# Both ends of layer one: tile 0's queries first, five d_ff steps collected by pairs, and an expert's transposes moved inside the last step

## The chip, the cores and the metric

The kernel runs on one core of a Trainium2 chip. The metric is the device time of one execution in microseconds (us). The five engines of the core are TensorE (PE in the rows; PEld is its weight load), VectorE (DVE), ScalarE (ACT), GpSimd (POOL) and SyncE (SP), which here issues nearly all transfers. Each engine works through its own instructions in order, and they meet by semaphores only.

## The reference

Three layers in a row, all in float32:

```python
# 1 linear attention: batch 4, 8 heads, 576 tokens, head size 64
q_s = exp(q - max(q, axis=-1)); q_s /= sum(q_s, axis=-1) + 1e-9
k_s = exp(k - max(k, axis=2));  k_s /= sum(k_s, axis=2) + 1e-9     # axis 2: tokens
kv  = einsum('bhsd,bhse->bhde', k_s, v)
x   = einsum('bhsd,bhde->bhse', q_s, kv)            # then rows of 2304 x 512
# 2 layer one: d_model 512, d_ff 1536
x = (sigmoid(x @ w_gate) * (x @ w_val)) @ w_out
# 3 layer two: 8 experts, d_ff 1024, capacity 576
e = argmax(x @ w_route); p = softmax(x @ w_route)[e]
rows of expert e, in token order: out = p * (relu(row @ w1[e]) @ w2[e])
```

## The kernel before, in words

**Numbers.** Where a product feeds layer one or an expert, each operand is split in two parts, hi (ScalarE copies, rounded) and lo (a subtraction), and the product is three matmuls: hi hi, lo hi, hi lo (L1084 to L1086). Weights are split on the chip in pieces of 128x1024: hi by ScalarE (L676), lo by VectorE for the gate weights (L875) and by GpSimd for value and output weights (L563).

**Attention** goes by batch b and pair p of heads (four pairs). Keys and queries lie as 96 rows by 6 tokens. The parts have letters: A and B (the maximum of the keys over tokens: per-partition maximum, transpose on TensorE, maximum, spread), E and K (exponentials), Q (the queries' sums and scaling), C (keys by values, gives `kv_bd`), D0 and D1 (transposes of the queries to `q_T`). X is the product `q_T` by `kv_bd`, one for each pair, which gives 128 of the 512 rows of x (transposed), split to `x_hi` and `x_lo`. Of batch 0 all is done first, in the order of one list, `FIRST_ATTENTION`, the same on all engines; the other batches are spread over the steps of layer one's tiles by a table.

**Layer one** has six tiles (u) of 384 tokens. A tile has twelve steps (f) of 128 columns of d_ff: gate product (bank `gate_ps`), sigmoid on ScalarE (L710), value product (`val_ps`), their product on VectorE (L965, counted by `gated`), split to `h_hi` (ScalarE L713) and `h_lo` (GpSimd L553), and two steps later the output product (L1155 to L1157) into three banks `acc_ps`. In tile 0 each engine splits the next weight pieces behind its part of a step (`pieces_at`). Thus ScalarE's order there is sigmoid, `h_hi`, pieces, sigmoid and so on.

**Routing** of a tile (logits on VectorE, ranks on TensorE) runs in the next tile, and ends with GpSimd scattering a list entry for each token into `slot_table` (L522).

**Experts.** The first one is known early; its rows are gathered inside the last tile. After that tile's last value product come eight groups of three transposes (`turn_rows`, L1215, alternating between two banks, two groups and then a wait for VectorE's `xd_lo`), the last two output products, then 16 units of the hidden product (`hidden`) and five chunks of the result (`result`). The ranks of the last tile are summed behind f = 0 of chunk 0 and the counts behind f = 6; from the counts VectorE makes the list of the other experts. GpSimd scatters the last tile's entries, waits for them, fetches the next expert's list of slots from `slot_table` (L593) and gathers its rows (L528, six transfers); the transposes of these rows stand between the matmuls of the last chunk. SyncE issues the expert's weights as soon as the list of experts is known.

Of the kernel before, what the change touches and what calls it, by code (L numbers as in the profile page):

```python
# [19 lines left out]
def linear_attention_moe_moe(nc, q, k, v, w_gate, w_val, w_out, w_route, w1, w2, out, capacity):  # L20
# [14 lines left out]
    TILES = N // T  # L35
    KC = D // P
# [24 lines left out]
    with ExitStack() as ctx:  # L61
# [24 lines left out]
        with ExitStack() as raw2:  # L86
            w1_raw = sb("w1_raw", [P, PIECES2, KC, WP2], F32, raw2)
            pad = sb("pad_s0", [P, FREE + WP * KC * WP2], F32, raw2)
            w2_raw = sb("w2_raw", [P, FC2, D], F32, raw2)
        w1_lo = sb("w1_lo", [P, PIECES2, KC, WP2], F32R)  # L90
# [27 lines left out]
        with ExitStack() as kqv:  # L118
            k_buf = sb("k_buf", [G, 2, J, DH], F32, kqv)
            q_buf = sb("q_buf", [G, 2, J, 2, DH], F32, kqv)  # L120
            v_buf = sb("v_buf", [G, 2, J, DH + 1], F32, kqv)
        xd_hi = sb("xd_hi", [P, KC, SLOTS], F32R)
        pad = sb("pad_kqv", [P, 3 * 2 * J * DH + 2 * J * (DH + 1) - KC * SLOTS])

        with ExitStack() as first_v:
            v1_buf = sb("v1_buf", [G, 2, J, DH + 1], F32, first_v)
            v2_buf = sb("v2_buf", [G, 2, J, DH + 1], F32, first_v)
# [6 lines left out]
        with ExitStack() as first_kq:  # L134
            k2_buf = sb("k2_buf", [G, 2, J, DH], F32, first_kq)
            k3_buf = sb("k3_buf", [G, 2, J, DH], F32, first_kq)
            q2_buf = sb("q2_buf", [G, J, 2, DH], F32, first_kq)
            q3_buf = sb("q3_buf", [G, J, 2, DH], F32, first_kq)
            v3_buf = sb("v3_buf", [G, 2, J, DH + 1], F32, first_kq)
        wr_all = sb("wr_all", [P, E, D])  # L140
        with ExitStack() as first_k:
            k1_buf = sb("k1_buf", [G, 2, J, DH], F32, first_k)
# [8 lines left out]
        kv_den = sb("kv_den", [P, 2])  # L151
        q_stat = sb("q_stat", [G, PAIRS, 2 * J])
# [26 lines left out]
        spare = sb("spare", [1, 1], U32)  # L179
# [20 lines left out]
        def bank(name):  # L200
# [18 lines left out]
        q_normed, q_turned, qT_ready = sem("q_normed"), sem("q_turned"), sem("qT_ready")  # L219
        raw_loaded = [sem(f"raw_loaded{i}") for i in range(3 * WP)]  # L220
# [23 lines left out]
        POOL_CONSTS, DVE_CONSTS = 8, 13  # L244

        FIRST_ATTENTION = [("pre", 0), ("A", 0), ("E", 0), ("pre", 1), ("A", 1), ("E", 1), ("B", 0), ("B", 1),
# [8 lines left out]
        ATTENTION = {}  # L255
        for p_ in range(PAIRS):
            for at_, kinds_ in enumerate((("kmax",), ("A",), ("qmax",), ("B",), ("E", "K"), ("Q",), ("C",), (), ("D0",), ("D1",))):
                place_ = 2 + 8 * p_ + at_
                ATTENTION.setdefault((place_ // 3, place_ % 3), []).extend((kind_, p_) for kind_ in kinds_)
# [9 lines left out]
        FIRST_GATHER = (8, 0)  # L269
        FIRST_SPLITS = {(3, 2): ("w1", 0), (4, 2): ("w2", 0), (5, 2): ("w1", 1), (6, 2): ("w2", 1),  # L270
# [23 lines left out]
        SPLIT_AFTER = {("K", 3): 0, ("C", 2): 1, ("C", 3): 2, ("D1", 3): 3, ("X", 3): 4}  # L294
# [16 lines left out]
        def k_of(b, p):  # L311
            return ((k_buf, k1_buf, k2_buf, k3_buf)[p] if b == 0 else k_buf)[:, :, :, :]

        def q_of(b, p):
            return (q2_buf, q3_buf)[p - 2][:, :, :, :] if b == 0 and p >= 2 else q_buf[:, p % 2]

        def v_of(b, p):
            return ((v_buf, v1_buf, v2_buf, v3_buf)[p] if b == 0 else v_buf)[:, :, :, :]

        def bank_of(kind, b, p):  # L320

            if b:
                return misc_ps if kind in ("A", "D0") else attn_ps
            even = {"A": misc_ps, "B": gate_ps, "C": val_ps, "D0": acc_ps[0], "D1": acc_ps[1]}
            odd = {"A": misc_ps, "B": gate_ps, "C": attn_ps, "D0": acc_ps[2], "D1": rank_ps}
            return (odd if p % 2 else even).get(kind)

        def x_bank(u, c):
            if u == 0:
                return misc_ps if c % 2 else attn_ps  # L330
# [11 lines left out]
        def runs(b):  # L342

            return [((T * u + lo - S * b) // J, (T * u + hi - S * b) // J, at, u)
                    for u in range(TILES) for bb, lo, hi, at in parts(u) if bb == b]

        def read_by(b):

            return (S * (b + 1) - 1) // T

# [4 lines left out]
        def _(sp):  # L355
            k_src = k.rearrange("b h (g j) d -> (b h) g (j d)", j=J)
            q_src = q.rearrange("b h (g j) d -> (b h) g j d", j=J)
# [3 lines left out]
            def load_k(b, p):  # L361

                n = PAIRS * b + p
                if b:

                    sp.wait_ge(kv_summed, 1 if n == PAIRS else n)
# [3 lines left out]
            def load_q(b, p):  # L370

                n = PAIRS * b + p
                if b:
                    sp.wait_ge(q_turned, 2 * (p + 1) if b == 1 and p < 2 else 2 * (n - 1))
# [944 lines left out]
```

## Time and profile before

| what | value |
|---|---|
| median of 3 runs | 763.17 us (762.61 to 764.96) |
| profiled execution, its own time | 764.7 us |
| its span | 763.1 us |
| PE busy | 725.1 us (95%), 4292 matmul records |
| DVE, ACT, POOL busy | 381.3, 297.8, 268.1 us (50%, 39%, 35%) |
| chain that ended last | PE 87%, DVE 4%, DMA 2%, issue 2%, ACT 2% |
| mean granted clock of TensorE | 0.994 |

TensorE is the engine to look at: it is idle in 38 us of the span, and most of that lies in the first 37 us and at one place near 585 us. A row of a timeline has start, duration, engine, line, operation, output and inputs, shapes and count, and in brackets the idle time before it and what ended that. Matmul records last longer than the distance between their starts, since they are pipelined; what one costs is the distance. After each transfer stands in the views how long it took from issue to landing.

### The profile page before, as it was taken

To read this page: it belongs to the slowest core of one execution; us is meant where nothing else is said; L and a number is where in the kernel's file an instruction comes from. 1 tells how busy PE (TensorE), PEld (TensorE's weight loads), DVE (VectorE), ACT (ScalarE), POOL (GpSimd) and SP (SyncE) were. 2 spreads that over 40 slices of the span, in tenths; PEclk is the share of its full clock that TensorE was granted. 3 is DMA by queue.
4 is the path that set the end of the run, shared out by engine and by line. 5 is a ranking of instruction groups with operands and counts; after the bars stand their busy time and mean duration, and the time that the engine had idled before them with its cause. 6 is when DMAs were issued, how large, how long until landed. Compare 5 with 4: busy or idle time off the path is not lost.

```text
span 763.1 us, 11443 instructions
## 1 busy us (share of the span) xinstructions
PE 725.1 (95%) x4292; PEld 655.2 (86%) x4292; DVE 381.3 (50%) x849; ACT 297.8 (39%) x511; POOL 268.1 (35%) x240
## 2 busy tenths in 40 slices
PE   1899999999999999999999999998997999999996
PEld 1698899999899988998999989997985997988984
DVE  7754533553485745674365328623952442433532
ACT  2675643113343464454421231433533333433432
POOL 4575741221332432332322122351554442241202
PEclk9999999999999999999999999999998999999999
DMA  9992199800111212111100011340105542351231
GB/s 213 267 292 49 43 124 156 230 2 1 42 46 49 48 33 56 47 49 31 43 0 1 1 42 56 110 118 2 42 1 154 192 130 99 117 172 72 100 124 48
DMA packets 87989, 64.94 MB, mean 85 GB/s; under 512 B 47364, under 2 KB 77576, under 8 KB 87816
## 3 DMA queue, kind: packets, MB, share of 16 engines
q1 hardware_dynamic: 83592, 54.85, 29.9%
q0 software_dynamic: 4352, 9.49, 4.0%
q8 instruction: 29, 0.48, 0.3%
q14 instruction: 16, 0.13, 0.1%
HBM read 49.32 MB, written 15.00 MB: 84 GB/s over the span
## 4 chain that ended last, share of the span: by engine, by line
PE 87%; DVE 4%; DMA 2%; issue 2%; ACT 2%; POOL 1%; SPq 0%; POOLq 0%; DVEq 0%; ACTq 0%
PE val_ps L1084 9%; PE val_ps L1086 9%; PE val_ps L1085 9%; PE gate_ps L1084 9%; PE gate_ps L1086 8%; PE gate_ps L1085 8%; PE acc_ps L1155 7%; PE acc_ps L1157 7%; PE acc_ps L1156 7%; PE acc_ps L1254 3%; PE acc_ps L1253 3%; PE acc_ps L1252 3%; PE attn_ps L1113 1%; PE misc_ps L1131 1%; DVE k_part L832 1%
## 5 line engine op out<-in xcount | busy, mean ns | idle before, releaser
L553 POOL TENSOR_TENSOR h_lo<-h_act,h_hi 128x384 fp32r<-128x384 f32 x72 | 82.5, 1146 | 259.1 <-ACT h_hi L713 259.1
L713 ACT ACTIVATE h_hi<-h_act 128x384 fp32r<-128x384 f32 x72 | 37.8, 525 | 230.0 <-DVE h_act L965 230.0
L965 DVE TENSOR_TENSOR h_act<-val_ps,h_act 128x384 f32<-128x384 f32 x72 | 40.0, 555 | 167.6 <-PE val_ps L1086 167.4
L898 DVE SCALAR_TENSOR_TENSOR product_buf<-row_buf,wr_all 128x512 bf16<-128x512 f32 x144 | 120.9, 881 | 0.6 <-ACT row_buf L685 0.5
L1084 PE MATMUL gate_ps<-x_hi,wg_hi 128*128 128x384 f32 x288 | 98.5, 342 | 0.5 <-ACT h_act L710 0.5
L1084 PE MATMUL val_ps<-x_hi,wv_hi 128*128 128x384 f32 x288 | 98.6, 342 | 0.0
L1086 PE MATMUL val_ps<-x_hi,wv_lo 128*128 128x384 f32 x288 | 96.8, 336 | 0.0
L1085 PE MATMUL val_ps<-x_lo,wv_hi 128*128 128x384 f32 x288 | 96.6, 335 | 0.0
L1086 PE MATMUL gate_ps<-x_hi,wg_lo 128*128 128x384 f32 x288 | 96.6, 335 | 0.0
L1085 PE MATMUL gate_ps<-x_lo,wg_hi 128*128 128x384 f32 x288 | 96.4, 335 | 0.0
L1155 PE MATMUL acc_ps<-wo_hi,h_hi 128*128 128x512 f32 x216 | 88.8, 411 | 0.0
L1157 PE MATMUL acc_ps<-wo_hi,h_lo 128*128 128x512 f32 x216 | 85.3, 395 | 0.0
L1156 PE MATMUL acc_ps<-wo_lo,h_hi 128*128 128x512 f32 x216 | 85.2, 394 | 0.0
L975 DVE TENSOR_TENSOR w_lo<-w_raw,w_hi 128x1024 fp32r<-128x1024 f32 x36 | 44.5, 1237 | 79.2 <-ACT w_hi L723 78.9
L1084 PEld LDWEIGHTS val_ps<-x_hi,wv_hi 128*128 128x128 f32 x288 | 54.1, 188 | 2.4
L1084 PEld LDWEIGHTS gate_ps<-x_hi,wg_hi 128*128 128x128 f32 x288 | 54.2, 188 | 2.1 <-issue 1.1
L1085 PEld LDWEIGHTS val_ps<-x_lo,wv_hi 128*128 128x128 f32 x288 | 54.1, 188 | 1.9
L1085 PEld LDWEIGHTS gate_ps<-x_lo,wg_hi 128*128 128x128 f32 x288 | 54.1, 188 | 0.4 <-issue 0.2
L1086 PEld LDWEIGHTS gate_ps<-x_hi,wg_lo 128*128 128x128 f32 x288 | 54.1, 188 | 0.0
L1086 PEld LDWEIGHTS val_ps<-x_hi,wv_lo 128*128 128x128 f32 x288 | 54.0, 188 | 0.0
L608 POOL DMA_INDIRECT out_rows<-y_row,out_slots x20 | 22.6, 1131 | 87.2 <-ACT y_row L759 50.9
L710 ACT ACTIVATE h_act<-gate_ps 128x384 f32<-128x384 f32 x72 | 35.4, 491 | 40.5 <-PE gate_ps L1086 40.2
(187 smaller groups left out, 1498.8 us busy)
## 6 DMA issues: line engine op xcount, KB each, us to landing
w_raw<-in_moe_w SPq DMA_DIRECT2D x36, 512.0 KB, 6.2
k_buf<-in_k SPq DMA_DIRECT2D x16, 288.0 KB, 3.2
q_buf<-in_q SPq DMA_DIRECT2D x32, 144.0 KB, 3.7
v_buf<-in_v SPq DMA_DIRECT2D x32, 144.0 KB, 3.6
moe_rows<-row_buf SPq DMA_DIRECT2D x18, 256.0 KB, 2.2
out_rows<-zeros SPq DMA_DIRECT2D x1, 4608.0 KB, 23.4
wg_raw<-in_moe_w_gate SPq DMA_DIRECT2D x6, 512.0 KB, 8.3
wv_raw<-in_moe_w_val SPq DMA_DIRECT2D x6, 512.0 KB, 7.0
```

The lines of the kernel that those rows point to most:

```text
L553: pool.tensor_tensor(h_lo[:, s, :], h_act[:, s, :], h_hi[:, s, :].bitcast(F32), ALU.subtract).then_inc(h_lo_set, 1)
L710: act.activation(h_act[:, s, :], gate_ps[:, 0:T], ACT.Sigmoid).then_inc(gate_opened, 1)
L713: act.activation(h_hi[:, s, :], h_act[:, s, :], ACT.Copy).then_inc(h_hi_set, 1)
L898: dve.scalar_tensor_tensor(out=product_buf[:, x % 2, :], in0=row_buf[:, g, :], scalar=1.0, in1=wr_all[:, e, :], op0=ALU.mult, op1=ALU.mult ...
L965: dve.tensor_tensor(h_act[:, s, :], val_ps[:, 0:T], h_act[:, s, :], ALU.mult).then_inc(gated, 1)
L975: dve.tensor_tensor(lo, raw, hi.bitcast(F32), ALU.subtract).then_inc(w1_lo_set if kind == "w1" else w2_lo_set, 1)
L1084: pe.matmul(ps, whi, xhi, start=n == 0, stop=False)
L1085: pe.matmul(ps, whi, xlo, start=False, stop=False)
L1086: mm = pe.matmul(ps, wlo, xhi, start=False, stop=last)
L1155: pe.matmul(ps, h_hi[:, s, tokens], wo_hi[:, f, :], start=f == 0, stop=False)
L1156: pe.matmul(ps, h_hi[:, s, tokens], wo_lo[:, f, :], start=False, stop=False)
L1157: pe.matmul(ps, h_lo[:, s, tokens], wo_hi[:, f, :], start=False, stop=f == FC - 1).then_inc(out_summed, 1)
```

## The change

**Opening.** Queries of batch 0 are laid out anew: the first 384 tokens of the batch (tile 0) as 128 rows by 3 tokens (`q_main`), the other 192 as 96 rows by 2 (`q_rest`), whose work is put off into tile 0's steps (kinds Rmax, Rexp, Rsum, R). The maximum of the keys starts with an elementwise maximum of halves and three transposes. Each engine has an order of its own. The first five products of layer one (gate 0, 1, 2 and value 0, 1) are collected pair by pair: as soon as one pair of heads has its `x_lo`, its three matmuls of each product are run, into five banks. `kv_bd` of batch 0 is written by ScalarE. Buffers of batch 0 lie where later weight pieces go, those of batch 1 have places of their own, so that their loads wait for less; the loads are in a new order.

**Last tile.** Three groups of the first expert's transposes stand ahead of the last value product, with three banks, one behind output product 10, and four between the first units; output product 11 stands behind unit 0. The ranks are summed behind f = 3 of chunk 0, the counts behind f = 0 of chunk 1.

**Lists of slots.** SyncE fetches them in place of GpSimd, for the next expert ahead of its w1 weights, which therefore are issued behind the wait for the scatters.

```diff
+        FIRST_DVE = order("H0 M0 A0 H1 M1 B0 A1 Q0 B1 H2 M2 C0 Q1 A2 B2 H3 C1 Q2 A3 X0 M3 W0 B3 C2 Q3 X1 C3 W2 X2 X3")
+        FIRST_PE = order("A0 B0 A1 B1 C0 D0 A2 B2 C1 X0 A3 D1 C2 B3 X1 D2 U0.0 U2.0 C3 U0.1 U2.1 X2 D3 U1.0 U3.0 U1.1 U3.1 "
+                         "U0.2 U1.2 U2.2 U3.2 X3 U4.0 U4.1 U4.2 U0.3 U1.3 U2.3 U3.3 U4.3")
+        OPENING = [("gate", 0, gate_ps), ("val", 0, val_ps), ("gate", 1, acc_ps[0]), ("val", 1, acc_ps[1]), ("gate", 2, acc_ps[2])]
...
-            load_k(0, 0), load_q(0, 0), load_k(0, 1), load_q(0, 1), load_k(0, 2), load_q(0, 2), load_v(0, 0)
-            load_k(0, 3), load_q(0, 3), load_v(0, 1), load_piece(0), load_piece(1)
-            load_v(0, 2), load_piece(2), load_v(0, 3), load_piece(3)
+            load_k(0, 0), load_q(0, 0), load_k(0, 1), load_q(0, 1), load_v(0, 0), load_piece(0)
+            load_k(0, 2), load_q(0, 2), load_v(0, 1), load_piece(1), load_k(0, 3), load_q(0, 3), load_v(0, 2), load_v(0, 3)
+            for n in range(2, 5):
+                load_piece(n)
+            load_rest_of_first()
+            load_k(1, 0), load_q(1, 0), load_piece(5), load_piece(6), load_v(1, 0), load_k(1, 1), load_q(1, 1), load_v(1, 1)
+            for n in range(7, 12):
+                load_piece(n)
...
+            def opening(n, c):
+                kind, f, ps = OPENING[n]
+                hi, lo, lo_set, done = (wg_hi, wg_lo, wg_lo_set, gate_summed) if kind == "gate" else (wv_hi, wv_lo, wv_lo_set, val_summed)
+                pe.wait_ge(x_lo_set, c + 1)
+                pe.wait_ge(lo_set, m + 1)
+                pe.matmul(ps[:, 0:T], hi[:, m, c, cols], x_hi[:, c, :], start=c == 0, stop=False)
+                pe.matmul(ps[:, 0:T], hi[:, m, c, cols], x_lo[:, c, :], start=False, stop=False)
+                mm = pe.matmul(ps[:, 0:T], lo[:, m, c, cols], x_hi[:, c, :], start=False, stop=c == KC - 1)
...
                         if u:
                             pe.wait_ge(row_copied, TC * (u - 1) + g + 1)
+                        else:
+                            pe.wait_ge(gate_opened, 3)
+                            pe.wait_ge(gated, 2)
...
+                if u == LAST and (f, m) == FIRST_TURNS:
+                    for k in range(TURNED_AHEAD):
+                        turn_rows(FIRST, k)
...
+            output(LAST, FC - 2)
+            for k in range(TURNED_AHEAD, KC):
+                turn_rows(FIRST, k)
+            unit(FIRST, 0)
+            output(LAST, FC - 1)
+            for k in range(1, UNITS):
+                unit(FIRST, k)
+                if k <= TURNS - KC:
+                    turn_rows(FIRST, KC + k - 1)
+            result(0, 0, lambda f: rank_sums(LAST) if f == 3 else None)
+            result(0, 1, lambda f: counts() if f == 0 else None)
...
             e1 = sp.value_load(expert_list[0:1, 1:2], min_val=0, max_val=E - 1)
+            for h in range(2):
+                sp.wait_ge(scattered[h], 16 * TC * (TILES // 2))
+            fetch_slots(e1)
             sp.wait_ge(h1_summed, UNITS)
...
                 e = pool.value_load(expert_list[0:1, bass.ds(i + 1, 1)], min_val=0, max_val=E - 1)
-                pool.wait_ge(filled, 16)
-                fetch_slots(e)
```

What it does to the order of the instructions, at three places. First TensorE at the end of the opening. Before (L1131 is X, L1084 to L1086 the three matmuls of a product):

```order
L1131 MATMUL attn_ps<-q_T,kv_bd 128x384 [waits kv_ready,qT_ready]
L1131 MATMUL misc_ps<-q_T,kv_bd 128x384 [waits kv_ready,qT_ready,k_maxed]
L1131 MATMUL attn_ps<-q_T,kv_bd 128x384 [waits kv_ready,qT_ready,x_lo_set]
L1131 MATMUL misc_ps<-q_T,kv_bd 128x384 [waits kv_ready,qT_ready,x_lo_set]
L1084 MATMUL gate_ps<-x_hi,wg_hi 128x384 [waits x_lo_set,wg_lo_set]
L1085 MATMUL gate_ps<-x_lo,wg_hi 128x384
L1086 MATMUL gate_ps<-x_hi,wg_lo 128x384
```

The same place now (L1303 is X, L1290 the queries' transposes, L1274 is C, L1315 to L1317 a pair's part of one of the five products):

```order
L1315 MATMUL gate_ps<-x_hi,wg_hi 128x384 [waits wg_lo_set,x_lo_set]
L1316 MATMUL gate_ps<-x_lo,wg_hi 128x384
L1317 MATMUL gate_ps<-x_hi,wg_lo 128x384
L1315 MATMUL acc_ps0<-x_hi,wg_hi 128x384 [waits wg_lo_set,x_lo_set]
L1316 MATMUL acc_ps0<-x_lo,wg_hi 128x384
L1317 MATMUL acc_ps0<-x_hi,wg_lo 128x384
L1303 MATMUL attn_ps<-q_T,kv_bd 128x384 [waits kv_ready,qT_ready,x_lo_set]
L1290 MATMUL rank_ps<-ident,q_main 128x128 [waits q_normed,qT_ready]
L1290 MATMUL rank_ps<-ident,q_main 128x128 x2
L1315 MATMUL val_ps<-x_hi,wv_hi 128x384 [waits wv_lo_set,x_lo_set]
L1316 MATMUL val_ps<-x_lo,wv_hi 128x384
L1317 MATMUL val_ps<-x_hi,wv_lo 128x384
```

The first products no longer stand behind all four X, but between them, and each goes to a bank of its own.

Second, ScalarE from the last `x_hi` of tile 0 to the third sigmoid, now (L790 `x_hi`, L801 a weight piece, L835 sigmoid, L838 `h_hi`; before, the same row of instructions stands there, with L671, L676, L710 and L713):

```order
L790 ACTIVATE x_hi<-attn_ps 128x384 [waits x_summed]
L801 ACTIVATE wo_hi<-wo_raw 128x1024 [waits raw_loaded4]
L835 ACT_TABLE_LOAD
L835 ACTIVATE h_act<-gate_ps 128x384 [waits gate_summed]
L838 ACTIVATE h_hi<-h_act 128x384 [waits gated]
L801 ACTIVATE wg_hi<-wg_raw 128x1024 [waits raw_loaded5]
L801 ACTIVATE wv_hi<-wv_raw 128x1024 [waits raw_loaded6]
L835 ACTIVATE h_act<-acc_ps 128x384 [waits gate_summed]
L838 ACTIVATE h_hi<-h_act 128x384 [waits gated]
L801 ACTIVATE wo_hi<-wo_raw 128x1024 [waits raw_loaded7]
L835 ACTIVATE h_act<-acc_ps 128x384 [waits gate_summed]
```

What moved is the banks: the second and third sigmoid read `acc_ps`, which the first output product overwrites.

Third, SyncE between the list of experts and the w1 weights of the second expert. Before (L475 and L476 read the list, L444 issues weights):

```order
L475 TENSOR_LOAD n_more [waits list_ready]
L475 ISA x2
L476 TENSOR_LOAD expert_list
L476 ISA x2
L444 ISA [waits h1_summed]
L444 DMA w_raw<-in_moe_w 128x4x256
```

And now (L531 fetches the slots, L523 issues weights):

```order
L562 TENSOR_LOAD n_more [waits list_ready]
L562 ISA x2
L563 TENSOR_LOAD expert_list
L563 ISA x2
L531 ISA [waits scattered1,scattered0]
L531 DMA in_slots<-slot_table 96x3x2
L531 ISA
L531 DMA in_slots<-slot_table 96x3x2
L523 ISA [waits h1_summed]
```

Two transfers and a wait for the scatters have come in ahead of the weights.

## Rows read from the trace of the kernel before

**Rows 1.** Who waited for whom, TensorE: us in total, times, longest.
```profile
PE misc_ps L1102 <- DVE k_part L832: 15.5, 7, 5.5
PE attn_ps L1215 <- DMA xr_buf<-moe_rows,in_slots: 5.4, 1, 5.4
PE attn_ps L1215 <- DVE xd_lo L981: 2.4, 2, 1.6
```
**Rows 2.** Busy time by stretch: stretch and length, engines, granted clock, DMA share, GB/s.
```profile
0.00:37.01 37.01, 17.90 (x137) 12.81 (x137) 29.19 (x61) 17.01 (x32) 19.38 (x23) 1.00 1.07 242
...
526.51:535.80 9.29, 6.91 (x43) 5.51 (x42) 4.41 (x10) 4.48 (x11) 1.00 (x1) 1.00 0.00 0
...
584.90:590.33 5.43, 0.01 (x2) 0.01 (x1) 0.00 (x0) 0.00 (x0) 4.21 (x5) 0.68 0.45 122
590.33:594.29 3.96, 3.96 (x15) 3.04 (x16) 0.92 (x2) 0.82 (x2) 3.05 (x4) 0.57 0.57 197
```
**Rows 3.** The X product, L1131: duration ns least, median, most; first and last start.
```profile
L1131 PE MATMUL rank_ps<-q_T,kv_bd x28: 326/341/515, 117.8 to 452.1; 128*128 128x192 f32 x16, 128*128 128x384 f32 x12
L1131 PE MATMUL attn_ps<-q_T,kv_bd x4: 847/926/1009, 32.0 to 35.7; 128*128 128x384 f32 x4
```
**Rows 4.** Timeline of the opening.
```profile
8.86 0.95 DVE L836 TENSOR_REDUCE q_stat<-q_buf 96x12 f32<-96x768 f32 x1 [0.58 <-DMA q_buf<-in_q]
```
**Rows 5.** Timeline of TensorE in tile 0's first steps.
```profile
38.00 0.33 PE L1084 MATMUL gate_ps<-x_hi,wg_hi 128*128 128x384 f32 x1
...
38.52 0.33 PE L1084 MATMUL gate_ps<-x_hi,wg_hi 128*128 128x384 f32 x1
...
48.60 0.39 PE L1155 MATMUL acc_ps<-wo_hi,h_hi 128*128 128x512 f32 x1
...
50.70 0.34 PE L1084 MATMUL val_ps<-x_hi,wv_hi 128*128 128x384 f32 x1
...
58.04 0.41 PE L1121 MATMUL misc_ps<-ident,q_buf 96*128 96x96 f32 x3
58.24 0.42 PE L1084 MATMUL val_ps<-x_hi,wv_hi 128*128 128x384 f32 x1
```
**Rows 6.** Timeline of ScalarE there.
```profile
39.13 1.28 ACT L710 ACT_TABLE_LOAD   x1
40.43 0.49 ACT L710 ACTIVATE h_act<-gate_ps 128x384 f32<-128x384 f32 x1
42.50 0.52 ACT L713 ACTIVATE h_hi<-h_act 128x384 fp32r<-128x384 f32 x1 [1.58 <-DVE h_act L965]
42.93 1.04 ACT L676 ACTIVATE wg_hi<-wg_raw 128x1024 fp32r<-128x1024 f32 x1
```
**Rows 7.** Timeline of VectorE there.
```profile
41.90 0.56 DVE L965 TENSOR_TENSOR h_act<-val_ps,h_act 128x384 f32<-128x384 f32 x1 [3.15 <-PE val_ps L1086]
44.00 1.23 DVE L875 TENSOR_TENSOR wg_lo<-wg_raw,wg_hi 128x1024 fp32r<-128x1024 f32 x1
```
**Rows 8.** Transfers of the whole run: KB each, median us to landing.
```profile
slot_table<-entry,slot POOLq DMA_INDIRECT x18, 3.8
in_slots<-slot_table POOLq DMA_DIRECT2D x6, 2.2 KB, 2.6
in_slots<-slot_table SPq DMA_DIRECT2D x2, 2.2 KB, 1.8
```
**Rows 9.** The chain of waits, 560 to 596 us: start, duration, what.
```profile
569.51 5.08 DMA slot_table<-entry,slot
...
577.11 5.63 DMA in_slots<-slot_table
...
583.58 2.03 POOL xr_buf L528
```
**Rows 10.** Timeline around the list of experts.
```profile
569.81 0.14 DVE L1038 TENSOR_SCALAR n_more<-t_sum 1x1 int32<-1x1 f32 x1
...
571.25 27.41 SPq L444 DMA_DIRECT2D w_raw<-in_moe_w  x8
```

More of the change, by code:

```diff
@@ L340, in parts, with runs, is_first, turn_bank @@
             return ends
-        def runs(b):
-            return [((T * u + lo - S * b) // J, (T * u + hi - S * b) // J, at, u)
-                    for u in range(TILES) for bb, lo, hi, at in parts(u) if bb == b]
+        def runs(b, m):
+            step, groups, first = (QJ, P, S * b) if m == 0 else (RJ, G, S * b + T)
+            ends = []
+            for lo in range(0, groups, T // 2 // step):
+                token = first + step * lo
+                at, u, hi = token % (2 * T), token // T, min(lo + T // 2 // step, groups)
+                if ends and ends[-1][2] + step * (lo - ends[-1][0]) == at:
+                    ends[-1] = (ends[-1][0], hi, ends[-1][2], u)
+                else:
+                    ends.append((lo, hi, at, u))
+            return ends
         def read_by(b):
             return (S * (b + 1) - 1) // T
+        def is_first(t):
+            return isinstance(t, int)
+        def turn_bank(t, k):
+            return (turn_ps + (rank_ps,))[k % 3] if is_first(t) else turn_ps[k % 2]
         block = ctx.enter_context(nc.Block())
@@ L487, in _ @@
                 e = sp.value_load(expert_list[0:1, bass.ds(i + 2, 1)], min_val=0, max_val=E - 1)
+                for h in range(2):
+                    sp.wait_ge(gathered[h], 16 * GH * i + 32 * GH)
+                fetch_slots(e)
                 sp.wait_ge(h1_summed, UNITS * i + 2 * UNITS)
@@ L533, in site @@
                 if u in ATTENDED:
[L534 removed]
+                    for kind, p in attention(u).get((f, m), []):
                         attend(ATTENDED[u], kind, p)
@@ L1115, in attend, with turn @@
                     mm.then_inc(kv_summed, 1)
[L1116 to L1118 removed]
+                if kind in ("D", "D0", "D1"):
+                    m = 1 if kind == "D1" else 0
+                    take(bank, qT_ready, turned(b, p, m))
                     pe.wait_ge(q_normed, n + 1)
[L1120 to L1122 removed]
+                    turn(bank, q_of(b, p)[0:G, QJ:QJ + RJ] if m else q_of(b, p)[:, 0:QJ], q_turned)
+                if kind == "R":
+                    take(rank_ps, rest_ready, p + 1)
+                    pe.wait_ge(rest_normed, 1)
+                    turn(rank_ps, q_rest[:, p], rest_turned)
+            def turn(bank, rows, done):
+                groups, steps = rows.shape[0], rows.shape[1]
+                for j in range(steps):
+                    mm = pe.transpose(bank[:, groups * j:groups * (j + 1)], rows[:, j].rearrange("g h d -> g (h d)"), ident[0:groups, 0:groups])
+                mm.then_inc(done, 1)
             def x_of(u, c):
```

462 lines of the change are left out of this document (289 added, 173 removed), and 4 rows, old and new, of the table FIRST_ATTENTION.

## The prediction

> **What bounds the kernel now.** I read the page first: TensorE is busy for 725.1 of 763.1 us, and the chain that ended last is TensorE for 87%. So only time in which TensorE waits, or runs slowly, can be won. The list of waits says where: 15.5 us for the key maxima of the first attention, 5.4 us once for the gathered rows of the second expert, 2.4 us in two waits at the end of layer one [rows 1]. The table by stretch gives the rest [rows 2]. The first product of layer one starts at 37.01; until then TensorE is busy 17.9 us. From 526.51 to 535.80 it works 6.91 of 9.29 us. From 584.90 to 590.33 it stands, and in the 3.96 us behind that its granted clock is 0.57 of full, between its two levels of 1.2 and 2.4 GHz.
>
> **The last tile: 2.8 us.** The two waits of 2.4 us [rows 1] stand at the start of each second pair of transposes: two banks, and VectorE's `xd_lo` of the pair before. Now three groups run ahead of the last value product, where only the gathered rows are needed, which came long before; by the end of output product 10 (2.1 us: 48.60 to 50.70 [rows 5]) the copies of the first groups are made. The fourth group may lag by some tenths behind `xd_lo` of the second, but unit 0 starts on the parts that are there. The stretch holds 9.29 us; without the two waits and the slow transposes behind them 6.5 remain. I take 2.8; bounds 1.5 (a wait is left at unit 0, or at unit 3 behind ScalarE, which must copy the rows of layer one first) and 3.0.
>
> **The second expert: 7.1 us.** The chain that ends the 5.43 us stand [rows 9, 10]: the list of experts is ready at 569.95, SyncE issues the expert's weights from 571.25 on, the last scatter (569.51) takes 5.08 us, the list of slots 5.63 (its like take 3.8 and 2.6 in the median, and 1.8 by SyncE where nothing else is under way [rows 8]), then GpSimd starts the gather at 583.58, and the third of its transfers lands at the end of the stand [rows 2], 6.75 us on. In the changed order the scatters start 2.8 us earlier with all the rest, at 566.7 for the last; counts stand two f later (1.4 us), so SyncE has its list at about 569.8. The weights now stand behind the scatters' wait, so the scatter lands without them: 566.7 + 3.8 = 570.5. Two issues and 1.8 us: 572.8. GpSimd 0.8 later, and 6.75: 580.3. TensorE wants these rows at 584.90 - 2.8 = 582.1. So the 5.43 us go, and with them the slow clock: 3.96 x 0.43 = 1.7. Sum 7.1. Late next are the weights themselves: issued at some 571.6 instead of 571.25, wanted at about 586 instead of 595; 14 us are left for what now has 24, and in the transfers [rows 8, 10] I see nothing that takes 14. Bounds: 7.1 and, with 5.08 for the scatter and 5.63 for the slots again, 585.4, that is 3.3 us of stand and up to 1.1 of clock: 2.7. I take the upper end, since the scatter and the list now run without the 2 MB of weights.
>
> The Trainium skill (DMA: Bandwidth & Descriptors, Issuing engines are not separate DMA queues) says that transfers end up on the same 16 engines whoever issues them, and interleave. By that rule SyncE as the issuer wins nothing by itself; what wins is that the list now goes ahead of the weights. In the sum nothing changes, but it gives the third rival below its chance.
>
> In the experts' loop SyncE's fetch now stands behind four w2 pieces, and w1 behind the fetch; GpSimd gathers only after the places of the results, and TensorE waits nowhere there now ([rows 1] has the one stand of 5.4). I cost it at nothing; if the fetch made w1 late, it would show as a stand at the first unit of an expert.
>
> **The opening: 3.4 us.** Loads first. Queries of 1.18 MB in all have landed at 8.86 [rows 4]; the pace over the opening is 242 GB/s [rows 2]. The last keys and queries now lie at 3.6 MB, since two weight pieces went ahead and a third of the queries away: 2.4 + 3.6/0.242 = 17.3, and a good microsecond to land: 18.5. (Before it was 2.7 MB.) On that I lay the engines' new orders with their rows (a maximum 0.95 for 96x768 [rows 4] and half for 128x384, X 1.3 at the slow pace and 0.65 at the fast one [rows 3], two records each): first `x_lo` at 20.6, first parts of the five products at 24.3, from there on TensorE never waits. Left to do at 24.3 are 20 parts of 0.52 us (38.00 to 38.52 [rows 5]), C 1.6, two X and D3: gate 0 would be complete at 36.7; some 5 us of this run at half pace, as all matmuls before 37.6 do now, which gives 1.6 more at most. I take 37.5, with 35.5 and 41 as bounds.
>
> Then a wait comes in. The first output product takes `acc_ps`, in which gates 1 and 2 and value 1 lie, so it waits for the third sigmoid. ScalarE and VectorE need for that, from 37.5: sigmoid 0.5, `gated` 0.6, `h_hi` 0.45, `wg_hi` 1.0, VectorE's `wg_lo` 1.3 and the new maximum over `q_rest` (0.95 x 1024/768 = 1.3), second `gated` 0.6, `h_hi` 0.5, `wo_hi` 1.0, sigmoid 0.5 [rows 6, 7]: 7.75, so 45.3. TensorE has ended its parts and value product 2 at 37.5 + 2.1 + 2.1 = 41.7 and stands 3.6 us. Before, the same work was done at 50.70 [rows 5] (value 2 and output 0 have changed places and cost the same). Gain 5.4. Against it stand ten single transposes that now come later: A and B of batch 1, and the eight of `q_rest`; three cost 0.2 [rows 5], so 1.1 with the switches. The stand may lower the clock: 5.4 us of it cost 1.7, 1.6 us some 0.4; between them, 0.9. Net 5.4 - 1.1 - 0.9 = 3.4. Bounds: 0 (gate 0 complete at 41) and 8 (VectorE or ScalarE quicker, no stand).
>
> At that place ScalarE also loads its table for the sigmoid. The row shows 1.28 us, and the sigmoid starting right behind it, 39.13 to 40.43 [rows 6]. The Trainium skill (ScalarE: Activation LUTs, What ACT_TABLE_LOAD costs) adds 1.38 us of drain to each switch. By that rule the output product would start at 46.7 and the sum be 1.4 less; by the trace, nothing is added. The trace disagrees with the rule here, so the sum goes by 1.28.
>
> In tile 0 the put-off work of `q_rest` (an exponential, two GpSimd operations, four copies) stands beside steps of 6.26 us; ScalarE's fullest step grows to about 8, and has the next gate product to hide behind. Cost nothing; if the cover fails, up to 2 us.
>
> **The sum.** 2.8 + 7.1 + 3.4 = 13.3. The profiled execution took 764.7 us (span 763.1 and 1.6 around it), so 751.4; it lies 1.5 above the median of the runs, 763.17. Predicted: 749.9, said as 750.
>
> **The rivals.**
> - No stand at the first output product: ScalarE's chain is shorter than 4.2 us. For it: the sequence now has much idle in it. Against: the weight copies stand in its order, and `wg_lo` and the new maximum ahead of `gated`. It gives 3.6 + 0.9 more: 745.5. Chance 0.17.
> - The opening wins little: attention's chain on VectorE, or loads, hold gate 0 back to 41 or later. For it: VectorE is busy 29.2 of the first 37 us [rows 2]. 753.5. Chance 0.18.
> - The gather is late still: list and gather meet the w1 weights, as the skill's rule has it, 5.6 us for a list. 2.7 in place of 7.1: 754.4. Chance 0.10.
> - Slower than before: the wait for the third sigmoid stands behind `wo_hi` of piece 7, and that behind its load, ahead of which 22 transfers of small rows now stand between pieces 4 and 7, where there were none. I expect it to land at 42; each microsecond after 44 costs one. The gain of 13.3 is gone when it lands at 57. Chance 0.03: 766.
> - The forecast: chance 0.52, own range 747.5 to 752.5.
>
> Together: range 744.5 to 756.5. Runs of this kernel can't tell 0.3% (2.3 us) from no change. Faster by more than that 0.94, same 0.03, slower 0.03.
>
> **What would show it.** In the changed profile: gate 0 of tile 0 complete near 37.5; the first output product near 45.3, and behind it a granted clock that is or isn't full; no wait of 1.6 at the last tile's transposes; slots landed near 572.8 and no stand of TensorE at the second expert's transposes, at about 13 us less than now. A list that takes over 5 us, or a stand at the first unit of the second expert, would make the middle term wrong; a first part of the five products after 28 the last.

## The result: 5.3 us faster, where 13.3 were forecast

The changed kernel takes 758.55 us in the median of seven runs (757.08 to 761.95), beside 763.85 for the kernel before on the same chip: a ratio of 0.9924, 95% interval 0.9904 to 0.9944. Timed once more beside the experiments it was 758.72 and 0.994 (0.9918 to 0.9962). The forecast was 750 with a range of 744.5 to 756.5. The direction was right, but the time lies above the range: the gain is less than half of what was forecast.

There are two profiled executions of the changed kernel, with spans of 760.4 and 755.8 us (761.95 and 757.37 in all; the first is 3.4 above the median of its runs, the second 1.3 below). The waits of TensorE in the first, in the form of [rows 1]:

```profile
PE misc_ps L1262 <- DVE k_half L966: 5.9, 2, 4.9
PE acc_ps L1345 <- ACT h_act L835: 5.2, 1, 5.2
PE misc_ps L1262 <- DVE k_part L970: 2.8, 5, 1.7
PE attn_ps L1419 <- DMA xr_buf<-moe_rows,in_slots: 2.0, 1, 2.0
PE rank_ps L1303 <- ACT q_T L782: 1.3, 1, 1.3
PE rank_ps L1290 <- ACT q_T L782: 1.3, 1, 1.3
...
PE attn_ps L1419 <- DVE xd_lo L1138: 0.3, 2, 0.2
```

A stand is a stretch in which TensorE does nothing. The waits on `xd_lo` of [rows 1], 2.4 us at the end of layer one, are gone (the 0.3 in the list stand at 645 and 699 us, among the experts), and the stand at the gathered rows is down from 5.4 to 2.0. New are 5.2 us at the first output product and, in tile 0 behind the opening, waits on `q_T` and all but 0.2 us of those on `k_part`. In the experts' loop TensorE waits for nothing but these 0.3 us, and at no expert's first unit, as forecast.

To see where a gain is made and where it is given back, I compare the start of the same instruction in two traces. ScalarE's activations `h_act<-gate_ps` serve for it, since there is one for each step. The table holds the start in the trace before, and by how much each other trace is ahead of it at that point (us; the last column is the span, and "unit 14" is the last one of the first expert that reads `gate_ps`):

```
                        tile 0,    tile 1,    tile 5,    unit 14   span
                        step 4     step 0     step 11
before (start)           63.18     126.90     522.51     559.85    763.1
the change, 1st trace    +3.35      -3.97      -3.43      -0.98     +2.7
the change, 2nd trace    +6.08      -1.17      -0.56      +1.90     +7.3
end edits alone (e1)     +0.02      +0.03      -0.09      +2.37     +7.5
tile 0 mended (e2)       +5.08      +3.11      +3.71      +6.17    +11.5
opening mended (e3)      +8.26      -2.15      -1.57      +0.89     +6.0
both mended (e4)         +9.20      +3.92      +4.47      +6.90    +12.3
pieces later (e5)       +10.36      +9.62     +10.22     +12.66    +16.4
```

In e3, e4 and e5 ScalarE copies weight pieces ahead of this sigmoid of step 4, so the first column makes them look slower than TensorE was: by the start of TensorE's first matmul behind that gate product (62.91 before) e3 is 9.9 us ahead and e5 11.1, the change 3.3 and e2 5.0.

The line of the first trace holds the whole result. The opening wins 3.35 us by step 4 of tile 0, and 6.08 in the other trace; 4.5 were forecast there. By tile 1 that is turned into a loss of 3.97: tile 0 gives back 7.3 us, 7.25 in the second trace. The last tile then wins 2.5 and the second expert 3.7 (5.4 in the second trace).

What tile 0 gives back stands in TensorE's timeline as idle time in brackets, with what ended it (columns: start, duration, engine and line, operation):

```profile
46.12 0.77 PE L1345 MATMUL acc_ps<-wo_hi,h_hi 128*128 128x512 f32 x1 [5.24 <-ACT h_act L835]
...
68.78 0.27 PE L1262 MATMUL misc_ps<-ident,k_part 96*128 96x96 f32 x1 [1.65 <-DVE k_part L970]
...
79.85 0.38 PE L1290 MATMUL rank_ps<-ident,q_rest 96*128 96x96 f32 x2 [1.28 <-ACT q_T L782]
...
85.99 0.27 PE L1262 MATMUL misc_ps<-ident,k_part 96*128 96x96 f32 x1 [0.32 <-DVE k_part L970]
...
101.06 0.28 PE L1262 MATMUL misc_ps<-ident,k_part 96*128 96x96 f32 x1 [0.43 <-DVE k_part L970]
...
121.68 0.92 PE L1303 MATMUL rank_ps<-q_T,kv_bd 128*128 128x192 f32 x4 [1.34 <-ACT q_T L782]
```

Behind the first row, five waits: 1.65 + 1.28 + 0.32 + 0.43 + 1.34 = 5.0 us. The trace before has 0.8 in the same steps. For the three larger ones the timelines show what stood in the way. The first: VectorE sums `q_rest` ahead of the key maxima that TensorE wants.

```profile
64.08 1.22 DVE L1017 TENSOR_REDUCE rest_stat<-q_rest 96x16 f32<-96x1024 f32 x1 [0.40 <-ACT q_rest L768]
...
67.13 1.51 DVE L970 TENSOR_REDUCE k_part<-k_second 96x128 f32<-96x768 f32 x1
```

The second: a copy of `q_rest` out of `rank_ps` stands on ScalarE behind a sigmoid, a table load and two exponentials, 79.48 instead of 76.3. The last: the fourth pair's second group of queries lies in `rank_ps`, the bank that tile 1's first X product takes.

### The profile page after: what moved, and what is told of

It is laid out like the page before. It is cut to its first block, busy times and chain, and to the rows that moved or that the text cites. A ratio compares the mean times of both kernels' runs of the same rounds, so it can differ in the third digit from the quotient of the medians.

```text
span 760.4 us, 11534 instructions
## 1 busy us (share of the span) xinstructions
PE 726.7 (96%) x4284; PEld 655.7 (86%) x4284; DVE 369.5 (49%) x847; ACT 293.5 (39%) x492; POOL 261.3 (34%) x240
## 4 chain that ended last, share of the span: by engine, by line
PE 85%; DMA 3%; SPq 3%; DVE 2%; ACT 2%; issue 2%; POOL 2%; DVEq 0%; ACTq 0%; POOLq 0%
PE val_ps L1243 9%; PE val_ps L1245 8%; PE val_ps L1244 8%; PE gate_ps L1243 8%; PE gate_ps L1245 8%; PE gate_ps L1244 8%; PE acc_ps L1345 7%; PE acc_ps L1347 7%; PE acc_ps L1346 7%; PE acc_ps L1464 3%; PE acc_ps L1463 3%; PE acc_ps L1465 3%; PE attn_ps L1274 1%; DVE k_part L970 1%; SPq L446 1%
## 5 line engine op out<-in xcount | busy, mean ns | idle before, releaser
L660 POOL TENSOR_TENSOR h_lo<-h_act,h_hi 128x384 fp32r<-128x384 f32 x72 | 85.7, 1190 | 263.2 <-ACT h_hi L838 263.2
L838 ACT ACTIVATE h_hi<-h_act 128x384 fp32r<-128x384 f32 x72 | 37.8, 525 | 224.6 <-DVE h_act L1122 224.5
L1055 DVE SCALAR_TENSOR_TENSOR product_buf<-row_buf,wr_all 128x512 bf16<-128x512 f32 x144 | 116.4, 848 | 4.0 <-ACT row_buf L810 3.8
L1243 PE MATMUL val_ps<-x_hi,wv_hi 128*128 128x384 f32 x280 | 96.0, 343 | 0.0
L1243 PE MATMUL gate_ps<-x_hi,wg_hi 128*128 128x384 f32 x276 | 94.6, 343 | 0.0
L1245 PE MATMUL val_ps<-x_hi,wv_lo 128*128 128x384 f32 x280 | 94.2, 336 | 0.0
L1244 PE MATMUL val_ps<-x_lo,wv_hi 128*128 128x384 f32 x280 | 93.9, 335 | 0.0
L1245 PE MATMUL gate_ps<-x_hi,wg_lo 128*128 128x384 f32 x276 | 93.0, 337 | 0.0
L1244 PE MATMUL gate_ps<-x_lo,wg_hi 128*128 128x384 f32 x276 | 92.8, 336 | 0.0
L1243 PEld LDWEIGHTS gate_ps<-x_hi,wg_hi 128*128 128x128 f32 x276 | 52.3, 189 | 1.1
L835 ACT ACTIVATE h_act<-gate_ps 128x384 f32<-128x384 f32 x70 | 34.5, 492 | 46.7 <-PE gate_ps L1245 46.3
L1345 PEld LDWEIGHTS acc_ps<-wo_hi,h_hi 128*128 128x128 f32 x216 | 40.9, 189 | 13.3 <-issue 5.5
## 6 DMA issues: line engine op xcount, KB each, us to landing
out_rows<-zeros SPq DMA_DIRECT2D x1, 4608.0 KB, 24.3
```

The costliest lines, as they stand in the source:

```text
L660: pool.tensor_tensor(h_lo[:, s, :], h_act[:, s, :], h_hi[:, s, :].bitcast(F32), ALU.subtract).then_inc(h_lo_set, 1)
L835: act.activation(h_act[:, s, :], gate_bank(u, f)[:, 0:T], ACT.Sigmoid).then_inc(gate_opened, 1)
L838: act.activation(h_hi[:, s, :], h_act[:, s, :], ACT.Copy).then_inc(h_hi_set, 1)
L1055: dve.scalar_tensor_tensor(out=product_buf[:, x % 2, :], in0=row_buf[:, g, :], scalar=1.0, in1=wr_all[:, e, :], op0=ALU.mult, op1=ALU.mult ...
L1243: pe.matmul(ps, whi, xhi, start=n == 0, stop=False)
L1244: pe.matmul(ps, whi, xlo, start=False, stop=False)
```

## The experiments

**e1, the end edits alone.** The kernel before, with the diff's parts for the last tile (turns ahead, unit 0 ahead of output 11) and for the lists by SyncE:

```
+            for h in range(2):
+                sp.wait_ge(scattered[h], 16 * TC * (TILES // 2))
+            fetch_slots(e1)
             sp.wait_ge(h1_summed, UNITS)
...
-                        turn_rows(0, 2 * c), turn_rows(0, 2 * c + 1)
+            for k in range(TURNED_AHEAD, KC):
+                turn_rows(FIRST, k)
+            unit(FIRST, 0)
+            output(LAST, FC - 1)
```

> The kernel before with only the two edits at the end: turns of the first expert's rows interleaved with the last tile, and the lists of slots by SyncE ahead of the weights. Opening and tile 0 as before. In the change's profiled run the last tile gave 2.6 us and the second expert 3.7, because the gather still landed 2.0 us late. Theory A (the closing is worth what the sum said for it and the opening lost the rest; the profiled run of the change, 3.4 above its median, was an unlucky one at the gather): 8 to 10 us faster than before, 754 to 756, and no stand at the second expert's transposes, since here nothing shifts. Rival B (the gather always meets the w1 weights): 5.5 to 6.5 us faster, 757.5 to 758.5, with a stand of some 2 us and a slow clock behind it. Rival C (the two parts do not add, the closing gives less than 5): the opening would then be no loss.

Measured: 757.85 us beside 764.56, ratio 0.9935 (0.9906 to 0.9964), so 6.7 us faster by the medians and 5.0 by the ratio (2.6 to 7.2). The two differ because three of the twelve runs took 764.8 to 766.3 and the other nine 756.4 to 758.9; what sets the three apart is not shown. That is nearest to rival B: the stand at the gathered rows is there, 2.2 us, but the clock behind it is full in this trace. The last tile gives 2.46 (the table), the second expert 5.1. As far as these runs can tell, the edits at the end alone are worth as much as the whole change, so the opening and tile 0 together won nothing. Since nothing ahead of the end has moved, this trace can be laid on the forecast for the second expert (the chain of waits: start, duration, what):

```profile
567.42 4.04 DMA slot_table<-entry,slot
571.67 0.34 SPq L462
572.20 1.99 DMA in_slots<-slot_table
575.01 0.93 POOL xr_buf L554
576.25 0.92 POOL xr_buf L554
577.47 6.67 DMA xr_buf<-moe_rows,in_slots
```

Last scatter 567.4 (forecast 566.7), landed 571.5 (570.5), list landed 574.2 (572.8), gather issued 575.0 (573.6), third group landed 584.1 (580.3), wanted 582.0 (582.1). Up to the gather each step is off by a few tenths, 1.4 us in all; the gather itself takes 9.1 us from its first issue where I took 6.75.

**e2, tile 0 mended.** Three moves in the changed kernel:

```
-  (ATTENTION_0, 8 + 6 * p_ + at_)
+  (ATTENTION_0, 8 + 6 * p_ + at_ - (2 if at_ == 0 and p_ else 0))
-  ATTENTION_0.setdefault((place_ // 3, place_ % 3), []).append((kind_, p_))
+  here_ = ATTENTION_0.setdefault((place_ // 3, place_ % 3), [])
+  here_.insert(0 if kind_ == "R" else len(here_), (kind_, p_))
-            if b == 1 and kind == "D1":
+            if b == 1 and kind == "D1" and p < PAIRS - 1:
```

> The changed kernel with three small moves in tile 0: the key maxima of pairs 1 to 3 of batch 1 two places earlier on VectorE (ahead of the sum over q_rest), the copies of q_rest ahead of the exponentials on ScalarE, and the last transpose group of batch 1 in another bank than the first X product of tile 1. The trace of the change shows five new waits of TensorE in tile 0 (1.65, 1.28, 0.32, 0.43, 1.34: 5.0 us). Theory (those waits are order alone, each released by the instruction that was moved): all five go, 5 us faster than the changed kernel, 753.5. Rival (VectorE and ScalarE are short of time in these steps, so the waits move to another place): under 2 us faster, 757 or more, with new waits nearby.

Measured: 752.89 us, ratio to before 0.9853 (0.9835 to 0.9872), 5.7 to 5.8 less than the change. The theory holds for the three moves together; they were not run one by one. From step 4 to tile 1 it loses 2.0 us instead of 7.3. All five waits are gone, and one of 0.7 us at another place is new:

```profile
PE acc_ps L1346 <- ACT h_act L836: 4.4, 1, 4.4
...
PE misc_ps L1291 <- DVE k_max L979: 0.7, 1, 0.7
...
PE misc_ps L1263 <- DVE k_part L971: 0.4, 2, 0.2
```

It stands behind a weight split of VectorE (`wg_lo`, 66.02 to 68.11) that takes 2.09 us instead of 1.23 while GpSimd works beside it.

**e3, the opening mended.** Weight pieces 5 to 10 are split behind steps 2 and 3, and the maximum over `q_rest` moves from place 3 to place 8:

```
+            if f < 4:
+                return range(EARLY + 3 * (f - 2), EARLY + 3 * (f - 1)) if f >= 2 else range(0)
...
-((3, "Rmax", 0),
+((8, "Rmax", 0),
```

> The changed kernel with one thing moved in the opening of layer one: ScalarE, VectorE and GpSimd split weight pieces 5, 6, 7 behind step 2 and 8, 9, 10 behind step 3 (instead of 5, 6 behind step 0, 7 behind step 1, 8, 9 behind step 2, 10 behind step 3), and the maximum over q_rest stands behind step 2. Theory A (TensorE stands 5.2 us at the first output product because ScalarE has weight copies and a load to wait for ahead of the third sigmoid, and the slow clock behind it costs 2.8 more): the third sigmoid runs near 41, the stand is under 0.5 us, the clock is full; 7 to 8 us faster than the changed kernel, 751. Rival B (the work that was moved is late behind it: loads, wg_lo or wo_lo of the next pieces): the stand goes and comes back at gate 4 or output 2; 3 us faster or less. Rival C (the clock stays slow without the stand): 5.2 faster, 753.3.

Measured: 756.24 us, ratio 0.9889 (0.9873 to 0.9905), 2.3 less than the change. Rival B. Theory A's first half is right: the stand at the first output product is down to 0.27 us, the third sigmoid starts at 41.50 and step 4 is 8.26 us ahead. Then tile 0 gives back 10.4 by the table. The first wait on `k_part` has grown from 1.65 to 4.13 us, and VectorE's timeline has the larger part of the cause:

```profile
65.63 0.39 PE L1264 MATMUL misc_ps<-ident,k_part 96*128 96x96 f32 x1 [4.13 <-DVE k_part L972]
```
```profile
58.33 2.42 DVE L1009 TENSOR_SCALAR q_stat<-q_stat 128x10 f32<-128x10 f32 x1
```
```profile
58.34 2.38 POOL L672 TENSOR_TENSOR wo_lo<-wo_raw,wo_hi 128x1024 fp32r<-128x1024 f32 x1
```

An addition on 128x10 numbers, 0.17 us in the trace of the change, takes 2.42 and ends with GpSimd's operation on a weight piece. Besides, ScalarE's three piece copies now hold the sigmoid of step 4 and the exponential behind it: TensorE is past the gate product at 53.01, the sigmoid starts at 54.92.

**e4, both.**

> The changed kernel with the moves of the opening and of tile 0 together. If both theories hold and the parts are independent, the sum: 12 to 13 us faster than the changed kernel, 746. If the loads or ScalarE become the bound once both are gone, less than the sum of the two kernels timed beside it: 749 to 752.

Measured: 752.23 us, ratio 0.9854 (0.9831 to 0.9877). The two don't add: it is 0.7 less than tile 0 mended alone, just above the 749 to 752 expected if a new bound came in. Two waits of 1.07 and 1.88 us stand behind the same addition (57.39, 2.43 us) and behind a `wg_lo` of 2.07 that met GpSimd too; the granted clock is 0.61 from 67 to 71.

**e5, the pieces later.** Both mended, and the split of pieces 10 to 17 each a step later, so that GpSimd has no `wo_lo` beside the query sums of pair 0:

```
-            start = EARLY + (3 * f + 1) // 2
-            return range(...)
+            ends = (5, 5, 8, 10, 11, 13, 14, 16, 17, 18, 18, 18)
+            return range(ends[f - 1] if f else EARLY, ends[f])
```

> The kernel with both mended (opening and tile 0), and one more thing: the splits of weight pieces 10 to 17 each one step later (2 pieces instead of 3 behind step 3, none that VectorE shares behind step 4), so that GpSimd's wo_lo of piece 10 no longer stands beside the query sums of pair 0. In the trace with both mended VectorE's addition on q_stat took 2.43 us instead of 0.17 and ended only after GpSimd's subtraction of 2.37, and two waits of TensorE stood behind it and behind a wg_lo of 2.07 (1.07 and 1.88 us, then 5 us at a granted clock of 0.67). Theory (VectorE's operations on SBUF alone wait out GpSimd's): both waits go and with them the slow clock, 4.6 us less than with both mended, 747.6. Rival (ScalarE and VectorE have too much between steps 4 and 6 in any order, or a piece is late now): new waits of the same size, 751 to 753.

Measured: 746.73 us, ratio 0.9768 (0.975 to 0.9787), 5.5 less than e4 where 4.6 were expected. From step 4 of tile 0 to tile 1 TensorE now has no wait, and the table gives back 0.7 there (1.45 by TensorE's own starts). The edit moves eight pieces at once, so it does not tell what the addition alone is worth. The addition takes 0.96 us, from 56.23 to 57.19, and GpSimd's operation beside it ends at 57.15:

```profile
54.76 2.39 POOL L671 TENSOR_TENSOR wv_lo<-wv_raw,wv_hi 128x1024 fp32r<-128x1024 f32 x1
```
```profile
56.23 0.96 DVE L1008 TENSOR_SCALAR q_stat<-q_stat 128x10 f32<-128x10 f32 x1
```

A second timing (e11 below) gave 748.03. This kernel is faster than the changed one, and than the one before by 2.2 to 2.3%.

**e6, the w1 weights behind the gather.** In SyncE's code of e5:

```
             for j in range(PIECES2):
+                if j == 1:
+                    sp.wait_ge(gathered[0], 16 * GH * 2)
                 load_piece2(e1, "w1", j)
```

> The kernel with the pieces one step later, and one wait in SyncE: of the second expert's w1 weights only the first piece goes ahead, the other three and w2 wait for the first three gathered row groups. All profiles with the list on SyncE show the same stand of TensorE of 1.9 to 2.2 us at the gathered rows, and a granted clock near half behind it. Theory (the gather, whose third transfer lands 9.2 us behind its first issue, rides behind 2 MB of weights that were issued 1 us ahead of it): it lands 2 us or more earlier, stand and slow clock go, 3.5 us less than the kernel timed beside it, 744. Rival A (the weights are then late: a stand at the third or fifth unit of the expert): no gain or a loss of 1 to 3. Rival B (GpSimd's issue of six indirect transfers at 1.2 us each sets the time): the stand stays at 2.

Measured: 753.03 us, ratio 0.9857 (0.9837 to 0.9877), 6.3 more than e5. The theory's mechanism is right and its price isn't. The third group lands 3.66 us after its issue, where it took 6.73 in e5:

```profile
565.16 3.66 DMA xr_buf<-moe_rows,in_slots
```

But ScalarE splits the second w1 piece ahead of copying out a result, and waits for it; TensorE waits for the bank of that result, and its granted clock in the 4 us behind that is 0.54:

```profile
573.51 1.06 ACT L851 ACTIVATE w_hi<-w_raw 128x1024 fp32r<-128x1024 f32 x1 [8.77 <-DMA w_raw<-in_moe_w]
```
```profile
575.19 0.80 PE L1474 MATMUL acc_ps<-w_hi,hid 128*128 128x512 f32 x1 [6.15 <-ACT y_row L891]
```

So rival A in its effect, but at another place than it said: not a unit of the expert, but a result product ahead of it.

**e7, the lists by GpSimd again.** The diff's part on `fetch_slots` undone in e5.

> The kernel with the pieces one step later, and the lists of slots issued by GpSimd again as before the change, so that SyncE issues the weights without waiting for the scatters. Theory A (what won at the second expert beside the earlier scatters is that the list goes ahead of the weights): the list takes 4 to 6 us again instead of 2, and the stand grows from 2 to about 5: 3 to 4 us slower than the kernel timed beside it. Rival B (the weights only meet the gather instead of the list, the issuer does not matter): within 1 us.

Measured: 752.36 us, ratio 0.9847 (0.9828 to 0.9865), 5.6 more than e5 by the medians (3.2 by the two profiled executions). Theory A, which said 3 to 4: the stand is 4.85 us, and the chain of waits shows scatter and list nearly as they were before [rows 9]:

```profile
556.69 5.57 DMA slot_table<-entry,slot
564.78 4.94 DMA in_slots<-slot_table
573.08 3.08 DMA xr_buf<-moe_rows,in_slots
```

The same steps in e5:

```profile
557.12 3.60 DMA slot_table<-entry,slot
561.48 2.19 DMA in_slots<-slot_table
566.95 6.73 DMA xr_buf<-moe_rows,in_slots
```

The edit moves both the order and the issuer, and the rows tell them apart. The order: scatter and list take 10.5 us instead of 5.8. The issuer: from the landed scatter to the list's transfer GpSimd needs 2.5 us (562.26 to 564.78), as it did before (574.59 to 577.11), and SyncE 0.8 (560.72 to 561.48). The gather's third transfer wins some of that back, 3.1 us instead of 6.7: the weights were issued long before it.

**e8, the change once more.**

> The changed kernel as it is, once more, for a second profile on the same chip as the three others. Its first profiled run was 3.4 us above its median. Theory: the second profile shows the same waits (5.2 at the first output product, five in tile 0 of 5.0 in sum, 2.0 at the gathered rows), and the second expert's part about 1.5 us shorter than the first profile showed. Rival: one of the waits is what varies from run to run.

Measured: 758.72. The stands are alike (4.6 at the first output product, the same five in tile 0, 1.9 at the gathered rows), and the second expert is 1.7 us shorter than in the first trace. What differs there is the clock. By stretch, the stand and the 4 us behind it, first trace, then second:

```profile
585.42:587.40 1.98, 0.00 (x2) 0.00 (x1) 0.86 (x1) 1.63 (x2) 1.67 (x2) 1.00 0.96 257
587.40:591.38 3.98, 3.98 (x14) 2.85 (x15) 1.28 (x3) 0.82 (x2) 2.96 (x3) 0.57 0.57 215
```
```profile
582.50:584.40 1.90, 0.02 (x1) 0.00 (x1) 0.00 (x0) 0.90 (x1) 1.59 (x2) 1.00 0.97 252
584.40:588.40 4.00, 4.00 (x26) 3.19 (x27) 2.50 (x4) 1.86 (x5) 3.09 (x4) 1.00 0.44 161
```

Fifteen loads of weights in 4 us at 0.57, twenty-seven at full clock.

**e9, e10: part of w1 ahead of the list.** In e5, SyncE issues the first one (e9) or two (e10) of the four w1 pieces before it waits for the scatters; e11 is e5 again, beside them.

> The kernel with the pieces one step later; SyncE issues the first of the second expert's four w1 pieces before it waits for the scatters and fetches the list, the other three behind the list. Its trace shows the transfer engines idle from 560 to 562 while the scatters land, then a DMA share of 1.0 to 1.1 from 564 to 572, with the third gathered group landing at 573.7 (6.73 us for a transfer that took 3.66 where the weights were held back). Theory (the volume of weights issued behind the list sets when the rows land): 0.5 MB fewer behind the list, the rows 1 to 1.5 us earlier, the stand 2.0 down to 0.5 to 1, and 1 to 2 us less in all with the clock. Rival (the piece slows the last scatter and the list by as much): within 0.5 us.

> The same with two of the four w1 pieces ahead of the scatters' wait. Theory: the rows land 2 us earlier than with none ahead, if list and scatter are not slowed by more than 1 us; stand and slow clock go, 3 us less. Rival (as with all four ahead, where the scatter took 5.57 and the list 4.94): the list lands later by 2 us or more and the stand stays at 2 or grows: 0 to 2 us more.

> The kernel with the pieces one step later, once more, to compare the two others with on the same chip: 746.7, and a stand of 2.0 us at the gathered rows.

Measured: 747.03 with one ahead (ratio 0.9756, 0.973 to 0.9781), 749.79 with two (0.9804, 0.9781 to 0.9827), 748.03 with none (0.978, 0.9754 to 0.9805). One ahead is 1.0 less than e11 and 0.3 more than e5, which these runs can't tell from no change; its trace is the rival's. Two ahead cost 1.8: the rival, with a stand of 3.5. With one, scatter and list take 5.41 and 2.87 us (3.89 and 2.05 with none), the gather's third transfer 3.82 (5.99); the stand is 1.7 (1.4). What the gathered rows win, the list loses.

## Why the prediction was wrong, step by step

**The last tile, 2.8: right.** 2.45 in the first trace, 2.46 in the second and in e1. The waits on `xd_lo` of 2.4 us are gone there.

**The second expert, 7.1: the mechanism right in the main, the size not.** It gave 5.1 in e1, 5.3 in e2, 5.4 in the second trace, and 3.7 in the first. The list did win by going ahead of the weights (e7). That SyncE as the issuer wins nothing by itself was wrong: e7 shows 1.8 us for it, and the sum had it in silently, with two issues at half a microsecond in place of GpSimd's 2.5. The term that failed is the last: "GpSimd 0.8 later, and 6.75". The 6.75 us from first issue to third landing were read in a trace in which the weights had been under way for 12 us; in the new order 2 MB are issued right ahead of the gather, and it takes 9.1. I had said that slots and scatter run without the weights, and had not asked what then runs with them. This is half of the third rival, which stood at 0.10 with 2.7 in place of 7.1: the gather met the weights, the list did not (2.0 us, where the rival had 5.6). The measured value lies between. The clock term was half right: with a stand of 2 us it is 0 or 1.7, as the run falls.

**The opening, 3.4: near in size, in part by luck.** At step 4, where the forecast has 4.5 (3.4, and 1.1 of transposes that come later), the two traces are 3.35 and 6.08 ahead; with tile 0 mended, 3.11 are left at tile 1. The first `x_lo` starts at 20.7 (20.6 in the forecast), the first parts of the five products at 24.9 (24.3), and from there to gate 0 TensorE waits for 0.2 us only. Gate 0 was complete at 36.7 (37.5). The first sigmoid starts at 37.35 all the same, since ScalarE's table load ends only then; an error of 0.8 us and one of 0.7 cancel, which is luck. The third sigmoid ended at 45.9 where 45.3 was worked out, by the chain that was named, but with 1.07 us of waiting for the load of piece 7, for which the copy could start at 44.4 and not at 42. TensorE was through with its parts at 40.9 (41.7). So the stand was 5.2 and 4.6 instead of 3.6, and the clock behind it cost 0.50 of 5.89 us, 2.9, in the first trace, instead of 0.9:

```profile
46.12:52.01 5.89, 5.89 (x15) 5.06 (x16) 5.81 (x3) 2.42 (x3) 5.73 (x4) 0.50 1.17 281
```

**The put-off work in tile 0, nothing, at most 2: this is the step that failed.** It cost 7.3 us from step 4 to tile 1. Of that 5.3 are waits that e2 takes away with three moves (idle time falls from 5.0 to 0.7 us, and each wait moves the starts behind it by a little more than its own length). The other 2.0 are still there in e2: the work that the opening no longer does, for which the forecast had 1.1. I had compared the sum of an engine's work with the length of a step, 8 us with 6.26, and found cover. The waits come from the order within a step: a sum of 1.2 us ahead of maxima, a copy of 0.3 behind exponentials, a bank shared with a product. None of them needs a full engine. That all of them go when only the order and one bank change is shown by e2; which move takes away which wait is read from the timelines. No rival held it: all looked at the opening or the end.

**The sum.** 13.3 less 5.3 for tile 0, 2.0 for the second expert and 0.3 for the last tile is 5.7; measured were 5.3 and 5.9. With tile 0 mended the same sum says 11.0, and e2 is 11.7 faster than before. The sum is not exact: it takes the opening at its forecast, and leaves out that the moved work cost 0.9 more than its 1.1.

The chance of 0.94 for faster held. The range did not: the one step costed at nothing had a bound of 2 that came from no row, and without its 5.3 us the time would have been near 753.2, inside the range.

## What to carry to other kernels

Put-off work is costed in the queue where it lands: for each instruction moved, name the next one behind it on its engine and who waits for that, and the bank it takes; comparing totals with step lengths is not enough. When a transfer is moved ahead of others, work out again how long the ones behind it take, since a duration read from the old order belongs to the old neighbours. After a change, lay the start of one instruction per step of both traces side by side: it shows in one table where a gain is made and where it is given back, three small moves at that place (e2) doubled the gain of the change, and with the moves in the opening and of the pieces (e5) it tripled.

## What the runs showed of the hardware

**VectorE and GpSimd wait each other out.** In the trace of the change a weight split of VectorE that takes 1.23 us took 4.95, beside three operations of GpSimd back to back:

```profile
46.19 2.38 POOL L670 TENSOR_TENSOR wo_lo<-wo_raw,wo_hi 128x1024 fp32r<-128x1024 f32 x1
48.53 1.00 POOL L660 TENSOR_TENSOR h_lo<-h_act,h_hi 128x384 fp32r<-128x384 f32 x1
49.49 2.36 POOL L670 TENSOR_TENSOR wv_lo<-wv_raw,wv_hi 128x1024 fp32r<-128x1024 f32 x1
```
```profile
47.99 4.95 DVE L1032 TENSOR_TENSOR wg_lo<-wg_raw,wg_hi 128x1024 fp32r<-128x1024 f32 x1
```

GpSimd's last ends at 51.85, VectorE's at 52.94, 1.1 later: it did its work behind all three. It goes the other way too: in e5 GpSimd's `h_lo`, otherwise 1.0 us, takes 2.00 (52.80 to 54.80) beside a `wg_lo` that ends at 53.92. The maxima and sums of VectorE (`TENSOR_REDUCE`) beside GpSimd keep their length (1.16 us at 59.98 in e4, beside GpSimd from 60.14). The Trainium skill (SBUF — State Buffer, SBUF: two separate sides) says that the two share a pair of ports under an exclusive lock: a VectorE instruction that uses both ports, or has two inputs in SBUF beside a GpSimd one that reads there, and a GpSimd instruction exclude each other, and the one that starts first has the pair for the whole instruction. The rows agree that one stands while the other runs; in the rows above VectorE stood through three instructions, two of which started after its own. What it costs here is bounded by e5: 5.5 us went when eight pieces were split a step later, and of the two waits that went with them one stood behind an addition of 0.17 us.

**The transfers are one pool.** The third gathered group takes 3.66 us from issue to landing with one piece of weights ahead of it (e6), 6.73 with 2 MB (e5) and 5.99 in the second trace of that kernel. Four pieces ahead of the list make scatter and list 5.57 and 4.94 us (e7), two make them 5.62 and 3.83, one 5.41 and 2.87, none 3.60 and 2.19 (e5). The Trainium skill (DMA: Bandwidth & Descriptors, Issuing engines are not separate DMA queues) says that transfers share the same 16 engines whoever issues them; these rows agree.

**The clock after a stand.** Behind a stand of 5.24 us (the change), 4.85 (e7) and 4.42 (e2) the granted clock was 0.50 over 4 us, the lower level of 1.2 GHz. Behind 6.15 (e6), 5.42 (before), 4.60 (the change again), 4.13 (e3) and 3.52 (e10) the mean over 4 us was 0.54, 0.57, 0.57, 0.60 and 0.57, a mix of the two levels. At the gathered rows, with stands of 1.35 to 2.20 us, it was 0.57 and 0.59 in two traces (1.98, 1.95) and 1.00 in seven (among them 2.20 twice). So the length of the stand alone does not decide there; what does is open, and it is worth about 1.7 us from one execution to the next.
